# Six groups of a rational feed-forward kernel: every denominator is summed by a DMA, with all lags one group longer

### Which function is being tuned?

```python
# stage 1: a causal convolution of 7 taps, each token and each of 8 heads with taps of its own
w = exp(weight_gen - max(weight_gen)); w = w / (sum(w) + 1e-9)       # over the 7 taps
x1[b, s, head, :] = sum_k w[b, s, head, k] * x_pad[b, s + k, head, :]  # head_dim 24
# stage 2: feed-forward with a rational activation
h = x1 @ w_in                                                        # 192 -> 2048
P = a[0] + a[1] * h + a[2] * h**2 + a[3] * h**3
Q = 1.0 + abs(b[0]) * abs(h) + abs(b[1]) * h**2
out = (P / (Q + 1e-6)) @ w_out                                       # 2048 -> 192
```

### What was edited?

All six groups take the way of groups 2 and 5: ScalarE writes |b0||h| into `den` and the scaled square into `beta`, and GpSimd issues a DMA that adds `beta` to `den`. The betas on GpSimd and the products on VectorE and GpSimd are gone. The logarithm runs 2 groups behind the first product, the gate 3 and the second product 4. `num` and `den` have four slots, `beta` three. The VectorE steps for sqrt|b1| stand earlier in the prologue, and the prologue's scratch rows `dprod` lie in `gate`.

```diff
--- before.py
+++ after.py
@@ -33,13 +33,14 @@
 GROUPS = len(GROUP_CHUNKS)
 GROUP_START = tuple(sum(GROUP_CHUNKS[:q]) for q in range(GROUPS))
 
-INVERT_LAG = 1
-GATE_LAG = 2
-LAG = 3
-RING = 3
+INVERT_LAG = 2
+GATE_LAG = 3
+LAG = 4
+RING = 4
 GATE_RING = 3
-POOL_GROUPS = (4,)
-DMA_GROUPS = (2, 5)
+BETA_RING = 3
+POOL_GROUPS = ()
+DMA_GROUPS = tuple(range(GROUPS))
 BANK0, BANK1 = 2, 5
 XT0, XT1 = 4, 1
 FIRST_XT1 = 2
@@ -98,7 +99,6 @@
         tap_sum = [sb(f"tap_sum{n}", [P, NH]) for n in range(2)]
         tap_inv = [sb(f"tap_inv{n}", [P, NH]) for n in range(2)]
         prod = [sb(f"prod{n}", [P, ROW]) for n in range(2)]
-        dprod = [sb(f"dprod{n}", [P, ROW]) for n in range(3)]
         conv = [sb(f"conv{n}", [P, ROW]) for n in range(2)]
         xt_hi = [sb(f"xt_hi{n}", [P, COLS], F32R) for n in range(2)]
         xt_lo = [sb(f"xt_lo{n}", [P, COLS], F32R) for n in range(2)]
@@ -107,8 +107,9 @@
 
         wi_stage = num[:, :, :].rearrange("p r w -> p (r w)")[:, 0:2 * FF].rearrange("p (n f) -> p n f", n=2)
         den = sb("den", [P, RING, GW])
-        beta = sb("beta", [P, 2, GW])
+        beta = sb("beta", [P, BETA_RING, GW])
         gate = sb("gate", [P, GATE_RING, GW])
+        dprod = [gate[:, n, 0:ROW] for n in range(3)]
         out_sb = [sb(f"out_sb{n}", [P, ROW]) for n in range(2)]
 
 
@@ -344,8 +345,8 @@
                     pool.sem_inc(pool_passed, 1)
                     pool.dma_start(slot(den, g), slot(beta, g), accum_op=ALU.add).then_inc(q_by_dma[n], 16)
                     return
-                if not first or q >= 2:
-                    wait_q(pool, t if q >= 2 else t - 1, (q - 2) % GROUPS)
+                if not first or q >= BETA_RING:
+                    wait_q(pool, t if q >= BETA_RING else t - 1, (q - BETA_RING) % GROUPS)
                 pool.wait_ge(abs_ready, GROUPS * t + q + 1)
                 pool.sem_inc(pool_passed, 1)
                 g = place(odd, q)
@@ -468,8 +469,8 @@
                         if first and q == DMA_GROUPS[0]:
                             act.wait_ge(root_ready, 1)
                         act.activation(slot(den, g), h_of(q), ACT.Abs, scale=absb[:, 0:1]).then_inc(abs_ready, 1)
-                        if not first or q >= 2:
-                            wait_q(act, t if q >= 2 else t - 1, (q - 2) % GROUPS)
+                        if not first or q >= BETA_RING:
+                            wait_q(act, t if q >= BETA_RING else t - 1, (q - BETA_RING) % GROUPS)
                         act.activation(slot(beta, g), h_of(q), ACT.Square, scale=root[:, 2:3]).then_inc(square_ready, 1)
                     else:
                         act.activation(slot(den, g), h_of(q), ACT.Abs).then_inc(abs_ready, 1)
@@ -578,6 +579,13 @@
             pre_softmax_end(0, 0)
             pre_softmax_end(1, 1)
             pre_conv(0)
+            dve.wait_ge(root_guess, 1)
+            dve.reciprocal(root[:, 1:2], root[:, 0:1]).then_inc(root_inverse, 1)
+            dve.wait_ge(root_inverse, 1)
+            dve.scalar_tensor_tensor(root[:, 2:3], root[:, 1:2], absb[:, 1:2], root[:, 0:1], ALU.mult,
+                                     ALU.add).then_inc(root_twice, 1)
+            dve.wait_ge(root_twice, 1)
+            dve.tensor_scalar(root[:, 2:3], root[:, 2:3], 0.5, None, ALU.mult).then_inc(root_ready, 1)
             wi_lo_half(0)
             dve.wait_ge(conv_steps, CONV_STEPS)
             pre_softmax_start(2, 0)
@@ -587,13 +595,6 @@
             pre_softmax_end(2, 0)
             pre_conv(1)
             dve.wait_ge(small_loaded, 2 * 16)
-            dve.wait_ge(root_guess, 1)
-            dve.reciprocal(root[:, 1:2], root[:, 0:1]).then_inc(root_inverse, 1)
-            dve.wait_ge(root_inverse, 1)
-            dve.scalar_tensor_tensor(root[:, 2:3], root[:, 1:2], absb[:, 1:2], root[:, 0:1], ALU.mult,
-                                     ALU.add).then_inc(root_twice, 1)
-            dve.wait_ge(root_twice, 1)
-            dve.tensor_scalar(root[:, 2:3], root[:, 2:3], 0.5, None, ALU.mult).then_inc(root_ready, 1)
 
             def gate_of(i, g, ring_full):
```

### What did one profiled run look like?

The page is one execution under the profiler, slowest core; times in us unless marked ns, Lnnn a source line. Parts: engine busy times, 40 slices in busy tenths (PEclk is TensorE's granted clock), DMA queues, the critical chain, the costliest instruction groups (busy, mean ns, idle before and its releaser), DMA issues.

```text
span 1490.7 us, 19206 instructions
## 1 busy us (share of the span) xinstructions
PE 1311.9 (88%) x6912; PEld 1175.2 (79%) x6912; DVE 1401.8 (94%) x904; ACT 1185.8 (80%) x966; POOL 1366.0 (92%) x704
## 2 busy tenths in 40 slices
PE   0399999999999999999999999999999999998998
PEld 0278888888888888888888888888888888888897
DVE  3998999999999999999999999999999999999986
ACT  1287888888788888778788888788878888878896
POOL 1889999999999999999999999999999999999632
PEclk9899999999999999999999999999999999999999
DMA  3422322322331322331321332231232232232112
GB/s 95 124 43 65 83 69 61 82 51 66 82 80 50 82 56 61 82 82 51 79 66 51 82 82 61 69 82 43 74 82 72 58 82 53 61 79 53 29 45 64
DMA packets 26270, 101.87 MB, mean 68 GB/s; under 512 B 2968, under 2 KB 9236, under 8 KB 26256
## 3 DMA queue, kind: packets, MB, share of 16 engines
q0 software_dynamic: 9216, 50.34, 16.6%
q1 hardware_dynamic: 16752, 51.36, 10.2%
q10 hardware_dynamic: 288, 0.00, 0.0%
HBM read 38.78 MB, written 12.58 MB: 34 GB/s over the span
## 4 chain that ended last, share of the span: by engine, by line
issue 39%; POOL 31%; DMA 13%; ACT 7%; PE 5%; SPq 2%; DVE 2%; POOLq 1%; ACTq 0%
POOL prod L322 18%; DMA den<-beta 12%; POOL beta L352 6%; ACT den L451 3%; POOL conv L322 3%; PE hps L679 3%; PE ops L689 3%; ACT den L475 2%; POOL conv L326 2%; SPq L240 1%; ACT xt_hi L414 1%; POOL taps L391 1%; POOL taps L377 1%; POOL den L359 1%; DMA num<-in_moe_w_in 1%
## 5 line engine op out<-in xcount | busy, mean ns | idle before, releaser
L689 PE MATMUL ops<-wo,gate 128*128 128x192 f32 x4096 | 700.3, 327 | 49.2 <-DVE gate L604 49.2
L689 PEld LDWEIGHTS ops<-wo,gate 128*128 128x128 f32 x4096 | 673.2, 190 | 77.8 <-DVE gate L604 62.6
L326 POOL TENSOR_TENSOR conv<-conv,prod 128x768 f32<-128x768 f32 (+2 forms) x192 | 556.1, 2896 | 15.0
L604 DVE SCALAR_TENSOR_TENSOR gate<-num,coef,den 128x1536 f32<-128x1536 f32 (+1 forms) x192 | 445.7, 2321 | 4.1 <-issue 3.1
L451 ACT ACTIVATE den<-den,one_eps 128x1536 f32<-128x1536 f32 (+1 forms) x192 | 276.1, 1438 | 199.9 <-DMA den<-beta 199.0
L322 POOL TENSOR_TENSOR prod<-xwin,taps 128x768 f32<-128x768 f32 (+2 forms) x192 | 380.6, 1982 | 3.4
L623 DVE SCALAR_TENSOR_TENSOR num<-num,coef,hps 128x1536 f32<-128x1536 f32 (+1 forms) x192 | 314.3, 1637 | 6.8
L620 DVE TENSOR_TENSOR num<-num,hps 128x1536 f32<-128x1536 f32 (+1 forms) x192 | 300.4, 1565 | 13.9 <-ACT num L478 13.8
L478 ACT ACTIVATE num<-hps,coef 128x1536 f32<-128x1536 f32 (+1 forms) x192 | 285.4, 1486 | 0.0
L454 ACT ACTIVATE den<-den 128x1536 f32<-128x1536 f32 (+1 forms) x192 | 258.6, 1347 | 5.1
L352 POOL TENSOR_SCALAR beta<-den,absb 128x1536 f32<-128x1536 f32 (+1 forms) x128 | 233.5, 1824 | 30.9 <-ACT den L475 16.5
(11 more groups left out here) (53 smaller groups left out, 886.8 us busy)
## 6 DMA issues: line engine op xcount, KB each, us to landing
den<-beta POOLq DMA_DIRECT2D x64, 768.0 KB, 5.6
xwin<-in_x SPq DMA_DIRECT2D x30, 960.0 KB
out<-out_sb SPq DMA_DIRECT2D x32, 384.0 KB, 2.4
taps_raw<-in_weight_gen SPq DMA_DIRECT2D x32, 112.0 KB, 2.2
wo<-in_moe_w_out SPq DMA_DIRECT2D x1, 1536.0 KB, 13.5
num<-in_moe_w_in SPq DMA_DIRECT2D x2, 512.0 KB, 6.8
num<-in_moe_w_in SPq DMA_DIRECT2D x4, 256.0 KB, 7.7
xwin<-in_x SPq DMA_DIRECT2D x1, 768.0 KB
```

Source lines behind the costliest of these rows:

```text
L326: pool.tensor_tensor(conv[parity][:, cols], conv[parity][:, cols], prod[k % 2][:, cols], ALU.add).then_inc(conv_steps, 1)
L604: dve.scalar_tensor_tensor(slot(gate, g), slot(num, g), coef[:, 0:1], slot(den, g), ALU.add, ALU.mult).then_inc(gate_ready, 1)
L689: last = pe.matmul(ops[:, j // 2, (j % 2) * D:(j % 2 + 1) * D], gate[:, g % GATE_RING, n * COLS + j * P:n * COLS + (j + 1) * P], wo[:, c, ...
```

### How fast was the old version?

| quantity | value |
|---|---|
| median of three runs | 1492.36 us (1492.22 to 1493.45) |
| profiled execution: its own time, its span | 1492.54 us, 1490.7 us |
| busy over the span: TensorE matmul, VectorE, ScalarE, GpSimd | 1311.9, 1401.8, 1185.8, 1366.0 us |
| GpSimd beta, line 352: count, mean | 128, 1824 ns |
| GpSimd product, line 359, from 200 to 1400 us: count, mean | 27, 2421 ns |
| ScalarE abs, line 475, 128x1536, from 200 to 1400 us: count, mean | 54, 1453 ns |
| DMA adding beta to den: count, size, median from issue to landing | 64, 768 KB, 5.6 us |
| share of 16 DMA engines' time: queue of those DMAs, queue of loads and stores | 16.6%, 10.2% |

### What was expected?

The prediction took GpSimd and VectorE to fill the 44.4 us tile before, and ScalarE to bound it at 41.6 us after. Saving 1.7 us over some 31 tiles: 1492 - 53 + 3 = 1442 us, range 1418 to 1474 us.

### What happened to the run time?

The edit saved 4.5% of the run time.

| kernel | median of its runs | ratio to the kernel before, 95% interval | mean tile |
|---|---|---|---|
| before | 1492.9 us | | 44.36 us |
| changed | 1425.97 us | 0.9552 [0.9536, 0.9569] | 41.98 us |

The mean tile is the distance of ScalarE's copies of an output tile (`out_sb`) to one another, over 25 to 27 tiles in the middle of each trace. The profiled execution took 1426.03 us, its span is 1424.2 us. The change is 67 us faster, inside the stated range of 1418 to 1474 us and 16 us under the likeliest value.

The account below looks back on a forecast made before the run.

Parts of the forecast that it names:

- The bound before is GpSimd and VectorE, 43.8 and 43.3 us of the tile: Steady tile before the change: these two engines fill its 44.4 us; TensorE has 40.8 and ScalarE 36.9 us.
- Each falls by the durations of what is taken away: VectorE to 35.6 us, GpSimd to 38 or 39 with its issues: VectorE loses products of 7.7 us; GpSimd loses 7.2 and 2.4 us, gains four DMA issues of 0.9 us each.
- ScalarE gains 4.7 us and becomes the bound at 41.6 us a tile: Four added squares on ScalarE, 2 x 1.43 + 2 x 0.92 = 4.7 us a tile; TensorE right behind at 40.8.
- The wait for the DMA goes, since the logarithm comes 12 us or more behind the square: ScalarE's 6.7 us a tile of waiting should go: the sum lands in 5.6 us plus at most some 5 us.
- The lags' price: End of the kernel: a longer drain gives about 3 us of the saving back.
- Coupling losses of about 1 us, a tile of 42.7 us, 53 us saved and 3 given back: ScalarE and TensorE, coupled through two halves of hps, lose about 1 us a tile; 1.7 x 31 = 53 us saved.
- The way to a slower kernel, at 45 us a tile: Late GpSimd issues or stretched DMAs stall ScalarE at the logarithm: 1510 us; chance of slower by over 0.2%: 0.09.

### Why was the prediction right, and where its steps were off?

The main cause of the measured outcome is this: before, VectorE and GpSimd together filled the tile of 44.4 us. The change takes the products off VectorE and the betas off GpSimd, and the tile falls to 42.0 us, of which ScalarE is busy 41.6. The new way of summing alone, with the lags of before and the buffers of the change, took 1417.5 us against 1491.7 us, ratio 0.950 [0.949, 0.952]. The longer lags and added buffers alone took 1461.2 us. Both together, the change, took 1426.0 us.

- *The bound before is GpSimd and VectorE, 43.8 and 43.3 us of the tile.* Right, and shown from both sides, though only on the kernel with the longer lags (1461.2 us), in which VectorE was busy 99% and GpSimd 98.5%. With VectorE's product cut to 64 columns it took 1381.6 us; with GpSimd's beta cut to 64 columns, 1400.7 us.
- *Each falls by the durations of what is taken away: VectorE to 35.6 us, GpSimd to 38 or 39 with its issues.* Mis-sized. Measured were 33.2 us, and 28.4 us plus at most 6 x 0.88 us of issues. The rows' durations were not the instructions' own. VectorE's gate of 1536 columns fell from 2.67 to 2.10 us and GpSimd's convolution add from 3.04 to 1.84 us with both lines untouched. The two engines hold one another up, which the trace before had shown: see the last section. As neither is the bound after the change, this did not shift the sum by itself.
- *ScalarE gains 4.7 us and becomes the bound at 41.6 us a tile.* Right: 1089.2 us busy in 26.2 tiles is 41.6 us. With the square cut to 128 columns in the changed kernel the time fell from 1426.0 to 1373.0 us, so ScalarE does set the pace. That the 4.7 us came out so exactly is in part luck. The squares of 1024 columns took 1.13 us in the records where the sum took the 1.01 us of an unscaled |h|. The scaled |h| of the four changed groups took 1.53 and 1.12 us where the unscaled had taken 1.45 and 1.01, which the sum put at nothing. These are 0.6 us a tile more, and the busy time, which counts overlapping instructions once, did not show them.
- *The wait for the DMA goes, since the logarithm comes 12 us or more behind the square.* It went, and the later logarithm is enough for that: it began 14.5 us or more behind the square, and with the longer lags alone the wait was gone too. But it was not needed, and this the prediction did not see. With the new way and the old lags ScalarE waited 0.2 us for a DMA in 1100 us. The 6.7 us a tile before came with GpSimd's backlog: an issue stood 4.5 to 5.3 us behind its square, and after the change 0.6 us in the mean. The share of the DMA engines came to 46.7% (about 45% was predicted), and a sum of 768 KB landed after 5.6 us as before.
- *The lags' price.* The prediction put 3 us for a longer drain. Against the kernel with the old lags and the new way the change spends 8.5 us more (1426.0 against 1417.5 us). By the two traces' spans (1424.2 and 1416.5 us), it reaches the first output copy 4.9 us later, needs 7.2 us more from tile 0 to tile 30 (41.96 against 41.72 us a tile), and gets 4.3 us back after that. In the steady tile ScalarE's busy time is the same, 41.6 us, and the difference is idle: 10.8 us against 4.4 us in 1100. In the changed kernel TensorE waits 1.4 us a tile for the copy of the output tile, and ScalarE then 0.28 us a tile for h; with the old lags TensorE waits 1.0 us and ScalarE not at all. The longer lags move that copy from the third to the fourth group of the next tile in ScalarE's order. That its place there does this is read from the traces and not shown; no run moved the copy alone.
- *Coupling losses of about 1 us, a tile of 42.7 us, 53 us saved and 3 given back.* This is the term that was mis-sized: the loss was 0.4 us (41.98 less 41.57), so the saving was 2.4 us a tile, 22 us more over 31 tiles. Against that, not all 31 tiles had it to give: those between the first output copy and that of tile 30 gave 63.9 us and not 74.4, since only 27 of them had 2.4 us to give: before, the first had taken 42.2 us and the last two 41.4 us each. The ends gave 2.5 us where 3 were to be lost. So the 50 us forecast became 50 + 22 - 10.5 + 5.5 = 67 us. TensorE, at 40.8 us busy in the prediction, really needs 40.29 us a tile: that is the tile in the two runs in which it is busy 100%, with the square cut (1373.0 us) and with VectorE's product cut (1381.6 us).
- *The way to a slower kernel, at 45 us a tile.* Its condition did not come: GpSimd waited 326 us in 1100 for the squares, so issues were prompt.

The lags alone brought 30.5 us in the old kernel, by another path. ScalarE's wait for the DMA vanished, and was replaced by 4.8 us a tile of waiting for VectorE and TensorE. The 1.3 us by which the tile fell show on VectorE. Its waits for GpSimd's betas fell away, 0.8 us a tile (22.1 us in 27 tiles before). Its product of 1536 columns fell from 3.04 to 2.32 us while its gate rose from 2.67 to 2.92 us, together 42.7 us busy a tile against 43.3. The traces show no more than that the overlaps with GpSimd had shifted; which lag or buffer did it was not tried, and the cause of these 30 us stays open.

### What carries over to other kernels?

Where two engines are both over 95% busy, ask first whether their instructions hold one another up. If so, work taken from one comes back in part on the other as well. Here VectorE's cut products gave GpSimd 5.1 us a tile, and GpSimd's cut betas gave VectorE 2.3 us. The relief reaches at most to the next engine's floor: 40.29 us in the first case, and 41.09 us, still held by VectorE, in the second. A wait for a DMA that is issued by a full engine may be that engine's backlog. Relieve the engine before you buy slack with longer lags, and test the lags apart: here they cost 8.5 us once the backlog was gone. And take the next engine's floor from a run in which it is busy 100%, not from its busy time at a slower pace.

### What did the runs show of the hardware?

VectorE instructions whose tensor inputs both lie in SBUF and GpSimd instructions on SBUF seem to take turns, although the records show both engines as busy. Three rows of the timeline of the kernel before show it:

```profile
671.36 1.54 POOL L322 TENSOR_TENSOR prod<-xwin,taps 128x768 f32<-128x768 f32 x1
671.50 3.01 DVE L628 TENSOR_TENSOR den<-den,beta 128x1536 f32<-128x1536 f32 x1
...
672.98 3.25 POOL L326 TENSOR_TENSOR conv<-conv,prod 128x768 f32<-128x768 f32 x1
```

VectorE's product starts 0.14 us into GpSimd's multiplication and ends 1.6 us after it (674.51 against 672.90). The convolution add that starts in between ends 1.72 us after the product does (676.23). The add took 1.83 us at the median with VectorE's product cut, and a product of 1536 columns 1.75 us at the least, each about 0.1 us more than what was left of it here once the other engine was done. So the rows fit instructions whose recorded time is their own and the wait for the other. That work taken from either engine lowered the busy time of the other, whose instructions were untouched, in both experiments that did so, fits it too, although single forms got longer. No run had either engine idle through the steady state, so the turns are inferred from durations. VectorE's multiplications that read h from PSUM never stretched: the one of 1536 columns took at most 1.744 us from 200 to 1300 us (durations: least, median, greatest, in ns):

```profile
L620 DVE TENSOR_TENSOR num<-num,hps x149: 1205/1741/1744, 201.8 to 1298.6; 128x1536 f32<-128x1536 f32 x99, 128x1024 f32<-128x1024 f32 x50
```

The Trainium skill, "SBUF — State Buffer", section "SBUF: two separate sides", says that VectorE and GpSimd share one pair of ports, held for a whole instruction by whoever starts first, and that a VectorE instruction with two SBUF inputs needs it against a GpSimd instruction that reads SBUF. The trace agrees, in the rows above and in the unstretched PSUM form.

The same section says that engine ports and DMA ports are disjoint. The runs agree: the DMA share rose from 0.27 to 0.59 and ScalarE's square of 1536 columns stayed at 1.53 to 1.54 us, its exponential from SBUF to SBUF at 1.49 us. What an issue costs GpSimd is another matter: its convolution product took 1.82 to 1.85 us right behind an issue, and 1.54 us at the least elsewhere, before and after the change.
